# Two-layer MLP on one core: both matmul layers issued as pairs of 64-row matmuls on the two halves of the array

**Profiler page.** One profiled execution on the slowest core, in us unless ns is written; L12 is line 12 of the kernel. 1 busy time (PEld: TensorE's weight loads), 2 busy tenths in 40 slices (PEclk: granted clock), 3 DMA queues, 4 the chain that ended last, 5 costly groups with the idle time before them and its releaser, 6 DMA issues.

```text
span 1055.0 us, 20777 instructions
## 1 busy us (share of the span) xinstructions
PE 1045.6 (99%) x8787; PEld 725.3 (69%) x8787; DVE 858.9 (81%) x1109; ACT 625.6 (59%) x1332; POOL 506.7 (48%) x369
## 2 busy tenths in 40 slices
PE   8999999999999999999999999999999999999998
PEld 3666767676767676767667776767676767676676
DVE  7999999697996969889697896979969698896611
ACT  6765656665547565557565566655475655575654
POOL 0003646554546455555545465545464555555433
PEclk9999999999999999999999999999999999999999
DMA  8101213111031320213112131120313102111100
GB/s 261 62 16 34 79 34 95 34 40 74 15 94 34 77 48 19 79 34 94 34 27 68 34 95 33 39 77 14 94 34 94 34 17 80 34 34 34 31 19 16
DMA packets 67685, 57.03 MB, mean 54 GB/s; under 512 B 56524, under 2 KB 60748, under 8 KB 65608
## 3 DMA queue, kind: packets, MB, share of 16 engines
q1 hardware_dynamic: 67468, 55.41, 18.7%
q10 hardware_dynamic: 124, 0.29, 0.1%
HBM read 29.34 MB, written 12.58 MB: 40 GB/s over the span
## 4 chain that ended last, share of the span: by engine, by line
PE 96%; DVE 3%; ACT 1%; DMA 0%; issue 0%; ACTq 0%; DVEq 0%
PE out_ps L908 32%; PE out_ps L917 16%; PE h_ps L867 8%; PE h_ps L869 8%; PE h_ps L870 8%; PE h_ps L868 8%; PE h_ps L883 5%; PE t_ps L867 2%; PE t_ps L869 2%; PE t_ps L868 2%; PE t_ps L870 2%; PE t_ps L883 1%; PE h_ps L964 1%; DVE gl L612 1%; DVE conv L570 1%; DMA xbuf<-in_x_dram 0%
## 5 line engine op out<-in xcount | busy, mean ns | idle before, releaser
L271 POOL TENSOR_TENSOR gl<-g,gh 128x512 f16<-128x512 f32 x360 | 504.7, 1427 | 540.4 <-ACT g L399 540.4
L398 ACT ACTIVATE gh<-h_ps 128x512 f16<-128x512 f32 x396 | 245.6, 620 | 340.4 <-PE h_ps L886 340.4
L908 PEld LDWEIGHTS out_ps<-wo,gh 128*128 128x128 f16 x4064 | 330.5, 98 | 42.1 <-issue 41.2
L908 PE MATMUL out_ps<-wo,gh 128*128 128x192 f16 x4064 | 354.5, 246 | 0.5 <-DVE wo L592 0.5
L563 DVE TENSOR_TENSOR prod<-xbuf,taps 128x768 f32<-128x768 f32 x186 | 278.5, 1510 | 0.0
L399 ACT ACTIVATE g<-h_ps 128x512 f32<-128x512 f32 x396 | 248.9, 628 | 0.0
L570 DVE TENSOR_TENSOR conv<-conv,prod 128x768 f32<-128x768 f32 x186 | 231.0, 1242 | 1.1
L612 DVE TENSOR_TENSOR gl<-g,gh 128x512 f16<-128x512 f32 x152 | 112.4, 752 | 144.8 <-ACT g L399 144.4
L917 PE MATMUL out_ps<-wo,gl 128*128 128x192 f16 x2032 | 184.9, 246 | 0.1
L917 PEld LDWEIGHTS out_ps<-wo,gl 128*128 128x128 f16 x2032 | 169.2, 98 | 0.5 <-DVE gl L612 0.5
L867 PE MATMUL h_ps<-xT,whA 128*128 128x512 f16 x388 | 147.1, 379 | 1.5 <-ACT g L399 1.3
(11 more groups left out here) (96 smaller groups left out, 778.7 us busy)
## 6 DMA issues: line engine op xcount, KB each, us to landing
xbuf<-in_x_dram SPq DMA_DIRECT2D x15, 1344.0 KB, 6.1
out_dram<-stage SPq DMA_DIRECT2D x31, 384.0 KB, 2.3
taps<-in_weight_gen_dram SPq DMA_DIRECT2D x16, 224.0 KB, 6.0
xT_again<-xT SPq DMA_DIRECT2D x30, 64.0 KB, 2.1
rawO<-in_moe_w_out_dram SPq DMA_DIRECT2D x4, 384.0 KB, 9.2
rawA<-in_moe_w_in_dram SPq DMA_DIRECT2D x2, 512.0 KB, 7.4
xbuf<-in_x_dram SPq DMA_DIRECT2D x2, 384.0 KB, 6.0
rawD<-in_moe_w_in_dram SPq DMA_DIRECT2D x1, 512.0 KB, 6.5
```

What stands on the lines that cost most here:

```text
L271: nc.gpsimd.tensor_tensor(gl[:, f % RING, :], g[:, f % RING, :], gh[:, f % RING, :], ALU.subtract).then_inc(s_gl_p, 1)
L398: nc.scalar.activation(gh[:, f % RING, :], h, ACT.Prelu, scale=SHRINK, alpha=SLOPE).then_inc(s_gh, 1)
L908: nc.tensor.matmul(out_of(m, j), gh[:, f % RING, j * P:(j + 1) * P], wo[:, f, part, :], start=f == 0 and (j % 2 == 0 or alone) and part == ...
```

**Old kernel.**

| what | value |
|---|---|
| median of 3 runs | 1057.24 us (1056.89 to 1058.8) |
| the profiled execution's own time | 1056.77 us |
| its span | 1055.0 us |
| TensorE matmul busy | 1045.6 us (99%), 8787 matmuls |
| TensorE weight loads busy | 725.3 us (69%) |
| VectorE busy | 858.9 us (81%) |
| ScalarE busy | 625.6 us (59%) |
| GpSimd busy | 506.7 us (48%) |
| granted TensorE clock | 0.999 |
| chain that ended last | PE 96%, DVE 3%, ACT 1% |

**Task.**

```python
def _attn_ref(x, weight_gen):                 # x (4, 4096, 192), weight_gen (4, 4096, 8, 7)
    w = softmax(weight_gen, over the 7 taps)
    x_pad = 6 zero rows ahead of each sequence
    out[b, s, h, g] = sum over k of w[b, s, h, k] * x_pad[b, s + k, h, g]
    return out                                 # group of 24 features per head

def _moe_ref(x, w_in, w_out):                 # x (16384, 192), w_in (192, 2048), w_out (2048, 192)
    h = x @ w_in
    g = np.maximum(0.01 * h, h)
    return g @ w_out
```

**Modification.** From the third tile on (`BY_PE` is 2) no matmul of the two layers uses all 128 rows. In the hidden layer each product over 128 rows becomes two over 64 rows; the halves of two neighbouring chunks run side by side, each into its own bank, and then change places. In the output layer each turn has an upper half for one output row and a lower half for another; the four turns are (0, 2), (1, 3), (2, 0), (3, 1), and each output row has a PSUM bank to itself. Two banks that held hidden chunks now hold output rows, so groups are of four chunks everywhere, and the rings of `gh`, `gl` and `g` hold 8 chunks and not 16. The third tile and the last group do the `gl` products in turns of their own. VectorE's pieces of convolution move up by one place in a tile, the copy of `xT` for the third tile goes to ScalarE, and the last tile's store is cut two and two.

```diff
-RING = 16
+RING = 2 * GROUP
...
-        SIZES = [(4, 4, 4, 4) if m < BY_PE or m == TILES - 1 else (6, 6, 4) for m in range(TILES)]
...
+        N_GROUPS = NG * TILES
+        HALVES = (slice(0, P // 2), slice(P // 2, P))
+        TURNS = [(0, 2), (1, 3), (2, 0), (3, 1)]
+        TURNS_WHOLE = [(a, b, True, True) for a, b in TURNS]
+        TURNS_LATE = [(a, b, True, False) for a, b in TURNS] + [(a, b, False, True) for a, b in TURNS]
...
+            if m < BY_PE:
+                return out_ps[:, j // 2, j % 2 * D:(j % 2 + 1) * D]
+            if j < 2:
+                return out_ps[:, j, 0:D]
+            return (t32_ps, t2_32_ps)[j - 2][:, 0:D]
...
                 one_lo(m, 3)
                 if m + 1 < TILES:
                     next_rows(m)
+                if ahead:
+                    conv_ops(m + 2, 0, CONV_TO[0])
                 one_lo(m, 7)
                 if ahead:
-                    conv_ops(m + 2, 0, CONV_TO[0])
+                    conv_ops(m + 2, *CONV_TO)
                 one_lo(m, 11)
                 if ahead:
-                    conv_ops(m + 2, *CONV_TO)
+                    conv_ops(m + 2, CONV_TO[1], N_CONV - 1)
...
+            FIRST = ("hi hi", "lo hi", "hi lo", "last", "rest")
+            SECOND = FIRST[:-1]
+
+            def half_product(m, f, half, what):
+                par = m % 2
+                rows, c = HALVES[half], slice(f * P, (f + 1) * P)
+                first, last = what == FIRST[0], half != f % 2 and what == SECOND[-1]
+                if what == "rest":
+                    w, moved = wlD, xT[rows, par, :, 1, :] if half == 0 else xT_again[rows, par, :]
+                else:
+                    w, b = {"hi hi": (whA, 0), "lo hi": (wlA, 0), "hi lo": (whA, 2), "last": (whD, 1)}[what]
+                    moved = xT[rows, par, :, b, :]
+                ins = nc.tensor.matmul(h_ps[f % GROUP][:], w[rows, c], moved, start=first and half == f % 2, stop=last)
+                if last:
+                    ins.then_inc(s_h, 1)
+                elif what == FIRST[-1]:
+                    ins.then_inc(s_half, 1)
+
+            def hidden(n):
+                m, i = n // NG, n % NG
+                f = i * GROUP
...
+                for pair in (f, f + 2):
+                    pe.wait_ge(s_g, m * NF + pair + 1 - GROUP + 1)
+                    for what in FIRST:
...
+                        half_product(m, pair, 0, what)
+                        half_product(m, pair + 1, 1, what)
+                for pair in (f, f + 2):
+                    pe.wait_ge(s_half, (n - BY_PE * NG) * GROUP + pair - f + 2)
+                    for what in SECOND:
+                        half_product(m, pair, 1, what)
+                        half_product(m, pair + 1, 0, what)
...
+            def project(n):
+                m, i = n // NG, n % NG
+                fs = range(i * GROUP, (i + 1) * GROUP)
+                pe.wait_ge(s_gh, m * NF + fs[-1] + 1)
+                lo_there = False
+                for k, (upper, lower, with_hi, with_lo) in enumerate(turns_of(n)):
...
+                    turn = turns_to[n] + k
+                    if turn >= 2:
+                        pe.wait_ge(s_turn, 2 * (turn - 1))
+                    products = [(gh, f, part) for f in fs for part in range(2)] if with_hi else []
+                    if with_lo:
+                        products += [(gl, f, 0) for f in fs]
+                    for a, f, part in products:
+                        if a is gl and not lo_there:
+                            wait_lo(m, f)
+                            lo_there = f == fs[-1]
+                        for half, j in ((1, lower), (0, upper)):
+                            rows = HALVES[half]
+                            ins = nc.tensor.matmul(out_of(m, j), a[rows, f % RING, j * P:(j + 1) * P], wo[rows, f, part, :],
...
+                            if (a, f, part) == products[-1]:
+                                ins.then_inc(s_turn, 1)
```

More of the change, by code:

```diff
@@ L61, in dynconv_mlp @@
     NG = NF // GROUP
-    assert DR == P // 2 and NF == 16 and RING == NF and K == 7
+    assert DR == P // 2 and NF == 16 and K == 7
     assert TILES % 2 == 0 and PART_SEQ == 32
@@ L159, in dynconv_mlp @@
         s_h = sem("s_h")
+        s_half = sem("s_half")
+        s_turn = sem("s_turn")
         s_gh = sem("s_gh")
@@ L186, in dynconv_mlp, with turns_of @@
         EARLY = 2
-        SIZES = [(4, 4, 4, 4) if m < BY_PE or m == TILES - 1 else (6, 6, 4) for m in range(TILES)]
[L191 to L203, removed]
+        N_GROUPS = NG * TILES
[3 more added lines that the diff above has]
+        TURNS_LATE = [(a, b, True, False) for a, b in TURNS] + [(a, b, False, True) for a, b in TURNS]
+        ROW_ORDER = (0, 2, 1, 3)
+        def turns_of(n):
+            return TURNS_LATE if n // NG == 2 or n == N_GROUPS - 1 else TURNS_WHOLE
+        turns_to = [0]
+        for n in range(N_GROUPS):
+            turns_to.append(turns_to[-1] + (len(turns_of(n)) if n >= BY_PE * NG else 0))
         def xT_block(par, b):
@@ L239, in out_of, with rows_of, wait_row @@
         def out_of(m, j):
[L241 to L247, removed]
+            if m < BY_PE:
[3 more added lines that the diff above has]
+            return (t32_ps, t2_32_ps)[j - 2][:, 0:D]
+        def rows_of(m):
+            return range(SUB) if m < BY_PE else ROW_ORDER
+        def wait_row(engine, m, j):
+            if m < BY_PE:
+                engine.wait_ge(s_out_ps, 2 * m + j // 2 + 1)
+            else:
+                turn = turns_to[NG * (m + 1)] - 2 + j % 2
+                engine.wait_ge(s_turn, 2 * turn + 1 + j // 2)
         def load_halos(queue, b):
@@ L335, in _ @@
                     transpose_x(m + 1)
-                    move_x(m + 1)
+                    if m + 1 > BY_PE:
+                        move_x(m + 1)
                 if m % 2 == 0 and m // 2 + 2 < CHUNKS:
@@ L342, in _ @@
             m = TILES - 1
[L343 to L346, removed]
+            sp.wait_ge(s_out_free, SUB * m + 2)
+            store_rows(m, 0, 2)
+            sp.wait_ge(s_last_row, 2)
+            store_rows(m, 2, SUB)
             for b in range(2):
@@ L390, in take_transposed, with leaky @@
                     nc.scalar.copy(xT_again[DR:P, t % 2, :], t_ps[0:DR, b, :]).then_inc(s_xT_a, 1)
[L392 to L399, removed]
+            def leaky(n, first=0, last=GROUP):
+                for f in range(n % NG * GROUP + first, n % NG * GROUP + last):
+                    act.wait_ge(s_h, n // NG * NF + f + 1)
+                    nc.scalar.activation(gh[:, f % RING, :], h_ps[f % GROUP][:], ACT.Prelu, scale=SHRINK, alpha=SLOPE
+                                         ).then_inc(s_gh, 1)
+                    nc.scalar.activation(g[:, f % RING, :], h_ps[f % GROUP][:], ACT.Prelu, scale=SHRINK, alpha=SLOPE
+                                         ).then_inc(s_g, 1)
             def copy_out(m):
@@ L408, in copy_out @@
                     act.wait_ge(s_conv, N_CONV * m)
-                for j in range(SUB - 1 if m == TILES - 1 else SUB):
-                    act.wait_ge(s_out_ps, out_done(m, j))
+                for j in range(2) if m == TILES - 1 else rows_of(m):
+                    wait_row(act, m, j)
                     nc.scalar.activation(stage[:, u, j, :], out_of(m, j), ACT.Copy, scale=out_scale[:, u, j:j + 1]
@@ L414, in early_step @@
             def early_step(n):
-                m, i, _ = GROUPS[n]
+                m, i = n // NG, n % NG
                 if i == 0 and m > 0:
@@ L426, in early_step @@
                     exp_taps(1)
+                if n == BY_PE * NG - 1:
+                    act.wait_ge(s_xT, DMA)
+                    nc.scalar.copy(xT_again[DR:P, BY_PE % 2, :].rearrange("p (j c) -> p j c", c=P),
+                                   xT[0:DR, BY_PE % 2, :, 1, :]).then_inc(s_xT_a, 1)
                 if n == 2:
@@ L429, in early_step @@
                     take_transposed(1, 0)
-                    leaky(3, 2)
+                    leaky(3, 2, GROUP)
                 else:
@@ L442, in step @@
                         hi_of_x(m + 1)
-                if i == 2 and m % 2 == 1 and m + 3 < TILES:
+                if i == NG - 1 and m % 2 == 1 and m + 3 < TILES:
                     exp_taps((m + 3) // 2)
@@ L663, in tile @@
                 one_lo(m, 15)
-                if ahead:
-                    conv_ops(m + 2, CONV_TO[1], N_CONV - 1)
                 if taps_ahead:
@@ L802, in _ @@
                 tile(m)
-            m, u, j = TILES - 1, (TILES - 1) % 2, SUB - 1
+            m, u = TILES - 1, (TILES - 1) % 2
             dve.wait_ge(s_stored[u], DMA * (m // 2))
-            dve.wait_ge(s_out_ps, out_done(m, j))
-            nc.vector.tensor_scalar(stage[:, u, j, :], out_of(m, j), out_scale[:, u, j:j + 1], None, ALU.mult
-                                    ).then_inc(s_last_row, 1)
+            for j in range(2, SUB):
+                wait_row(dve, m, j)
```

(81 more changed lines are left out.)

**After the run.** New time over old: 0.9863, so faster.

The changed kernel takes 1043.29 us (median of 4 runs, 1042.28 to 1043.47), the kernel before 1057.33 us beside it (1056.89 to 1058.8): a ratio of 0.9863, 95% interval 0.9846 to 0.988. That is 14.0 us less.

A forecast was written before the change was run, and what follows sets the result against it. The prediction took TensorE to bound the kernel: 1057 us, less 17 us for changes of row count left out, plus 4 us of waits and nothing for the pair slot, gives 1044 us, between 1034 and 1078.

The forecast's parts named there:

- The change takes away no columns: TensorE's matmuls in both layers: all products run as 64-row pairs, with as many column slots for a tile as before.
- 0.19 us for a group, 92 groups, some 17 us: Borders of TensorE's output groups: leaving out changes between 128-row and 64-row matmuls saves 0.19 us in each of 92 groups.
- Nothing for the pair slot: Output layer: no time added for two matmuls and two weight loads in a slot of 82.6 ns.
- the case that I gave as the strongest for a slower kernel: Output layer: doubled weight loads and matmuls lengthen a slot some 6 ns, 35 us more, about 1079 us; slower had 0.35.
- the 0.35 for slower: Whole kernel: the chance given to a slower result, beside 0.58 for faster and 0.07 for no difference.
- The slack is about 1 us in a group, now and then TensorE will wait, 4 us: Hidden groups: with four banks and VectorE at 81%, later lo parts and bank releases make TensorE wait, 4 us in all.

**Why the prediction was right.**

**The main cause, stated outright.** The changed kernel is 14.0 us faster (1043.29 us) because TensorE no longer goes between 128-row and 64-row matmuls twice in each group. Each such pass cost about 0.1 us: 0.31 us from one start to the next where 0.216 us is the streaming. Four other kernels give the same price, within 0.02 us. The kernel before with 29 groups more was 7.5 us slower, of which 5.9 us or 0.20 us a group is left when a new wait of 1.6 us is taken off. Pairs in only one of the two layers, which keeps both passes, made it 24.6 or 24.1 us slower than pairs in both, 0.20 us for each of 120 groups. The kernel before with full 128-row matmuls in place of the 64-row ones had no gap at these borders and got 22.1 us back out of 55.2 us of added columns, 0.22 us for each of 99 groups.

**"The change takes away no columns."** Right, and the pairs themselves gain nothing. With pairs in the hidden layer only the kernel took 1066.69 us, in the output layer only 1066.16 us, both slower than before (ratios 1.0084 and 1.0087). Whoever tried the two halves of the change one at a time would drop both.

**"0.19 us for a group, 92 groups, some 17 us."** Right, slightly low: 0.62 us for each tile of three groups, 32.0 us down to 31.4, or 18.8 us in all (29 such tiles, and 0.8 us for the last).

**"Nothing for the pair slot."** Right, though the rows before could not show it to 2 or 3 ns. A slot with two matmuls and two weight loads takes 82.5 ns, as one with one of each took 82.6. With four and four in it, the output layer cut in quarters of 32 rows, slots still began 0.08 us apart. So the case that I gave as the strongest for a slower kernel, 6 ns more for a slot and 1079 us (1 us outside my own range), did not come near, and the 0.35 for slower leaned on it too much.

**"The slack is about 1 us in a group, now and then TensorE will wait, 4 us."** The size was about right, the picture was not. In the steady tiles TensorE doesn't wait at all. About 5.3 us are lost in one place, the third tile, where ScalarE stood 5.28 us in front of the exponential of the taps, in the last 2.7 us of them with full hidden banks queued behind it; 1.65 us of the loss is a stretch at half the granted clock (0.50, the 1.2 GHz level) that followed TensorE's idle times of 2.08 and 0.69 us. The size that I took for spread waits and this one loss happen to be close, which is luck. It is luck too that the total fits so well: the gain was put 1.8 us too low and the loss 1.3 us too low, and the two cancel for the most part.

**Why the loss was hard to take away.** With ScalarE's order mended the kernel took 1042.11 us, 1.2 us less: TensorE waited 2.5 us for VectorE's low part instead. With that low part moved ahead too, 1042.04 us: waits of 3.2 us in the next two tiles. VectorE was behind, and in its new order, which the change had brought along, it stayed behind longer: with both mends its first pause behind 105 us came at 162.3 us, and at 136.6 us when its pieces of convolution were put back too. Its operations are longer in the new order, as more of them run beside GpSimd's: 219 us busy in 250 us, and 196 us with the places of before in the changed kernel. Which of the two, the shorter operations or the place of the low parts, took the waits away was not separated. With all three edits, and the clock at full in all but one of five runs, the kernel took 1039.22 us (ratio 0.9831 to the kernel before, 0.9817 to 0.9844), 4.1 us less than the changed kernel, and the fastest of all that ran.

**What stays open.** Whether two halves may write one bank at the same time was not tried; so it isn't shown that each output row needs a bank to itself. The Trainium skill says in "TensorEngine Tiling (Array Packing)", section Restrictions and Gotchas, that different row tiles cannot access the same PSUM bank at once; no run here shows it. Nor is it settled why the clock fell behind a wait of 2.5 us in some runs of a kernel (1044.18 us at a mean granted clock of 0.996) and not in another (1040.37 us at 1.000), nor what the stretch at half clock cost the changed kernel as a whole (1043.29 us with it, and 1043.29 us in a run at 1.000).

**What to carry to other kernels.**

In a kernel bound by TensorE, look in the trace at the distance of starts where matmuls of different row counts meet; if a gap is there, count the borders, and bring everything to one form rather than add pairs to one layer, since half of such a change is slower than none. A wait that goes and comes back elsewhere with the same size, as 2.1, 2.5 and 3.2 us did here, can belong to an engine that is behind from the start; look at that engine's busy time per stretch under both orders before moving single waits about. Edits that give nothing one by one may give together.

**What the runs showed of the hardware that was not expected.**

- The same VectorE instructions take different time by their place against GpSimd's. The addition of the convolution took 1504 ns in the mean in the changed kernel and 1114 ns in the fastest one, the multiplication 1247 and 1045 ns, and GpSimd's subtraction 1589 and 1311 ns; single VectorE operations of 128x768 took mostly about 0.94 or 1.91 us. In the changed kernel the long ones lie beside a GpSimd subtraction for over 90% of their time, the short ones for under a third. The page rows, of the changed kernel and of the fastest:

```profile
L286 POOL TENSOR_TENSOR gl<-g,gh 128x512 f16<-128x512 f32 x360 | 562.5, 1589 | 468.6 <-ACT g L414 468.6
...
L592 DVE TENSOR_TENSOR conv<-conv,prod 128x768 f32<-128x768 f32 x186 | 279.7, 1504 | 1.1
```

```profile
L286 POOL TENSOR_TENSOR gl<-g,gh 128x512 f16<-128x512 f32 x360 | 462.2, 1311 | 564.7 <-ACT g L414 564.7
...
L593 DVE TENSOR_TENSOR conv<-conv,prod 128x768 f32<-128x768 f32 x186 | 207.3, 1114 | 1.1
```

  By the Trainium skill ("SBUF — State Buffer", section Who interferes with whom) a VectorE instruction with two SBUF inputs contends with a GpSimd instruction that reads SBUF, for ports that the page calls an exclusive lock. The longer operations beside GpSimd's agree with it; no run here had one of the two engines without the other.
- Eight instructions of TensorE, four weight loads and four matmuls of 32 rows by 192 columns, fit a slot of 0.08 us; two of each, of 64 rows, cost 82.5 ns as did one of each.
- The granted clock was 0.50, the 1.2 GHz level, right behind idle times of 2.08 and 0.69 us, and it was full again at 111.3 us while TensorE went on working. Behind one idle time of 2.5 us it fell in the profiled run of one kernel and stayed at 1.00 in that of another.
